# Attention, hard routing and soft routing in one kernel: factors by column halves, a new order for the last two experts' slot logits, a reload in two pieces and five output waves

**Profiler page.** How to read it: one execution, slowest core, us unless ns; L and a number is a source line. 1 busy time by engine, 2 the same in 40 slices (tenths; PEclk the granted TensorE clock), 3 DMA queues, 4 the chain that set the end, 5 groups by cost and what they waited for, 6 DMA issues and landing times.

```text
span 310.5 us, 6921 instructions
## 1 busy us (share of the span) xinstructions
PE 262.7 (85%) x2652; PEld 208.4 (67%) x2652; DVE 210.6 (68%) x864; ACT 89.9 (29%) x214; POOL 91.8 (30%) x110
## 2 busy tenths in 40 slices
PE   8999999424334599999899899999999999999892
PEld 3999999422223377777677687687778777775381
DVE  4685689977988968888878888888884100943113
ACT  1521354100000022242252251351352443643132
POOL 6001020000004401552551641642645472032600
PEclk9999999955555579999999999999999999999997
DMA  7999942220030040140140130131133312010027
GB/s 250 414 418 426 417 172 70 68 87 1 0 135 20 20 137 0 38 144 3 38 144 6 36 135 11 39 109 37 38 100 112 106 41 79 0 76 7 9 76 287
DMA packets 14272, 33.43 MB, mean 108 GB/s; under 512 B 2720, under 2 KB 8096, under 8 KB 13216
## 3 DMA queue, kind: packets, MB, share of 16 engines
q1 hardware_dynamic: 11680, 30.20, 26.5%
q0 software_dynamic: 2560, 2.79, 3.6%
HBM read 26.86 MB, written 6.13 MB: 106 GB/s over the span
## 4 chain that ended last, share of the span: by engine, by line
PE 60%; DVE 17%; POOL 9%; issue 6%; DMA 5%; ACT 2%; DVEq 0%; POOLq 0%; ACTq 0%
PE psum L545 16%; PE psum L553 14%; POOL kq_sb L388 9%; PE psum L443 5%; DMA kq_sb<-x_by_token,tokens 5%; PE psum L572 4%; PE psum L636 3%; PE psum L426 3%; PE psum L458 3%; DVE feats L1181 2%; PE psum L582 2%; DVE feats L995 2%; DVE x L1094 1%; PE psum L595 1%; PE psum L758 1%
## 5 line engine op out<-in xcount | busy, mean ns | idle before, releaser
L388 POOL DMA_INDIRECT kq_sb<-x_by_token,tokens x40 | 41.3, 1032 | 106.8 <-DVE tokens L1160 91.3
L870 ACT ACTIVATE v_flat<-psum 128x544 f32<-128x544 f32 x64 | 39.9, 624 | 89.7 <-PE psum L545 89.7
L402 POOL DMA_INDIRECT slot_logits_by_token<-kq_sb,tokens x40 | 40.1, 1002 | 56.8 <-ACT kq_sb L898 24.0
L1181 DVE TENSOR_TENSOR feats<-digit_pad,steps 128x640 bf16<-128x640 int16 (+1 forms) x86 | 43.3, 537 | 0.3
L545 PE MATMUL psum<-kq_sb 128*128 128x272 f32 x128 | 39.8, 427 | 1.5 <-ACT kq_sb L863 0.9
L636 PE MATMUL psum<-mask_pad,feats 128*128 128x32 bf16 (+1 forms) x490 | 22.3, 179 | 20.9 <-DVE feats L1181 18.0
L553 PE MATMUL psum<-v_flat,kq_sb 128*128 128x272 f32 x128 | 38.9, 417 | 0.0
L545 PE MATMUL psum<-kq_sb,v_flat 128*128 128x272 f32 x128 | 37.5, 406 | 0.9 <-ACT kq_sb L915 0.7
L636 PEld LDWEIGHTS psum<-mask_pad,feats 128*128 128x128 bf16 x490 | 19.3, 99 | 27.9 <-DVE feats L1181 12.8
L553 PE MATMUL psum<-v_flat 128*128 128x272 f32 x128 | 37.6, 409 | 0.0
L545 PEld LDWEIGHTS psum<-kq_sb 128*128 128x128 f32 x128 | 23.0, 198 | 5.5 <-issue 2.4
(11 more groups left out here) (248 smaller groups left out, 444.8 us busy)
## 6 DMA issues: line engine op xcount, KB each, us to landing
u_sb<-u SPq DMA_DIRECT2D x8, 1024.0 KB, 19.5
kq_sb<-wts SPq DMA_DIRECT2D x8, 512.0 KB
v_flat<-wts SPq DMA_DIRECT2D x8, 512.0 KB, 4.5
kq_sb<-kT SPq DMA_DIRECT2D x4, 512.0 KB, 5.7
v_flat<-v SPq DMA_DIRECT2D x4, 512.0 KB, 7.8
kq_sb<-qT SPq DMA_DIRECT2D x4, 512.0 KB, 10.0
x_by_token<-x SPq DMA_DIRECT2D x4, 512.0 KB, 3.2
out<-x SPq DMA_DIRECT2D x2, 768.0 KB, 3.9
```

The source lines that it names most:

```text
L388: pool.indirect_dma_start(out=xg[0:rows, b, :], out_offset=None, in_=x_dram, in_offset=bass.IndirectOffsetOnAxis(ap=tokens[0:rows, which, ...
L402: pool.indirect_dma_start(out=l2_dram, out_offset=bass.IndirectOffsetOnAxis(ap=tokens[0:rows, which, b:b + 1], axis=0), in_=l2_now[0:rows, ...
L870: act.activation(hT[:, f % 2].rearrange("p (b t) -> p b t", b=2), psum[:, 2 + 2 * (f % 2):4 + 2 * (f % 2), 0:HALF], ACT.Relu)\
L1181: dve.tensor_tensor(above[:, a * P:z * P].rearrange("p (g j c) -> p g j c", j=shape[2], c=side), digit_pad[:, a * side:z * side].rearrange ...
```

**Starting point.**

| what | us |
|---|---|
| time, median of 3 runs | 312.59 (311.59 to 312.97) |
| time of the profiled execution | 312.27 |
| span of the profiled execution | 310.5 |
| PE busy in the span | 262.7 (85%) |
| DVE busy | 210.6 (68%) |
| ACT busy | 89.9 (29%) |
| GpSimd busy | 91.8 (30%) |
| stretch 20 to 40: PE, DVE, ACT busy | 20.00, 12.24, 5.08 |
| stretch 40 to 55: PE, DVE, ACT busy | 14.57, 14.28, 6.38 |
| stretch 120 to 240: PE, DVE busy | 114.78, 97.39 |

**Reference program.**

```python
# 1: attention; q, k, v are (4, 4, 1088, 32), S1 and S2 are (8, 32)
phi(x) = outer(S1 x, S2 x)                 # 64 features for each token and head
num = phi(q) @ (phi(k).T @ v); den = phi(q) @ sum(phi(k)) + 1e-6
x = (num / den) as (4352, 128)             # one row per token
# 2: hard routing
logits = x @ w_gate                        # (4352, 8)
assigned = greedy over the sorted logits, at most 544 tokens an expert
for e in range(8): y[assigned == e] = relu(x[...] @ w1[e]) @ w2[e]     # 128 -> 1024 -> 128
# 3: soft routing, 4 slots for each of 8 experts
l = y @ phi                                # (4352, 32)
d = softmax over tokens of l; slot_input = d.T @ y
slot_out[e] = relu(slot_input[e] @ w1[e]) @ w2[e]
out = softmax over slots of l @ slot_out   # (4352, 128)
```

**Change tried.** Five things change.

- Factors: instead of one matmul per tile with the tile as the stationary operand, the 64-column projection is stationary and half a group (up to 512 tokens) is the moving operand. The two halves of a group go to partitions 0 to 63 and 64 to 127 of one bank. ACT copies the bank to `abT`, PE turns it back with one transpose per pair of tiles, and ACT copies the result as before, all in one bank. The copies and transposes are ordered one group ahead.
- Network output: `yT` is copied as two halves, the first once its own sum over the chunks is complete.
- Last turn: its logits come first, in matmuls of their own into PSUM, where DVE reads them; its rows are turned later. The exponentials of the token softmax come ahead of the column factors' own. Some small matmuls without use for the result (`keep_warm`) are gone.
- Slot logits of the seventh expert get a block of their own (`l2_next`), the bulk rows are those of five turns and are loaded and normalised one network sooner, and the last reload comes in two pieces on two semaphores.
- Output: five waves instead of four; stores of the odd waves are issued by ACT, the others by SyncE; of the last wave's four banks DVE copies three.

```diff
-OUT_WAVES = ((0, 1), (1, 4), (4, 7), (7, PER_QUAD))
+OUT_WAVES = ((0, 1), (1, 2), (2, 4), (4, 6), (6, PER_QUAD))
 YW = D + 2
+BULK = PHASES - 2
...
+ABT_BANK = (0, 6)
...
+        l2_next = e3[:].rearrange("p e t -> p (e t)")[:, 0:BLOCKS * SLOTS].rearrange("p (b s) -> p b s", s=SLOTS)
...
+        LAST_WAVE = len(OUT_WAVES) - 1
+        BY_SCALAR = [n for n, (w, q, _) in enumerate(OUT_BANKS) if q == 1 or q == 3 and w < LAST_WAVE]
...
+            sp.wait_ge(S["l2_scattered"], 16 * BLOCKS * BULK)
+            sp.dma_start(l2t[:, 0:TILES], l2_rows).then_inc(S["l2_loaded"], 16)
             load_expert(PHASES, 1, PHASES + 1)
 
-            sp.wait_ge(S["l2_scattered"], 16 * BLOCKS * (PHASES - 1))
-            sp.dma_start(l2t[:, 0:TILES], l2_rows).then_inc(S["l2_loaded"], 16)
             sp.wait_ge(S["rows_ready"], 1)
             sp.dma_start(l2_rows, l2t[:, 0:TILES]).then_inc(S["rows_stored"], 16)
             sp.wait_ge(S["rows_stored"], 16)
             sp.wait_ge(S["l2_scattered"], 16 * TURN_TILES)
-            sp.dma_start(l2t[:, 0:TILES], l2_rows).then_inc(S["l2_loaded"], 16)
+            first = 4 * len(QUAD_BANKS[0])
+            sp.dma_start(l2t[:, 0:first], l2_rows[:, 0:first]).then_inc(S["c_loaded"], 16)
+            sp.dma_start(l2t[:, first:TILES], l2_rows[:, first:]).then_inc(S["c_loaded_later"], 16)
...
+                if w % 2 == 0:
+                    first, end = 4 * a, min(4 * z, TILES)
+                    sp.wait_ge(S["out_copied_v"], 3 + 2 * w if w == LAST_WAVE else 2 * w + 2)
+                    sp.wait_ge(S["out_copied_a"], 1 + 2 * w if w == LAST_WAVE else 2 * w + 2)
+                    sp.dma_start(out_rows[:, first:end], o_sb[:, first:end]).then_inc(S["stored"], 16)
...
-                if turn < PHASES - 1:
+                if turn < BULK:
                     pool.wait_ge(S["l2_now_copied"], turn + 1)
                 else:
                     pool.wait_ge(S["rows_stored"], 16)
-                    pool.wait_ge(S["now_ready"], turn - PHASES + 2)
+                    pool.wait_ge(S["now_ready"], turn - BULK + 1)
+                source = l2_next if turn == PHASES - 1 else l2_now
                 pool.sem_inc(S["pool_passed"], 1)
                 for b, rows in enumerate(rows_of):
                     pool.indirect_dma_start(
                         out=l2_dram, out_offset=bass.IndirectOffsetOnAxis(ap=tokens[0:rows, which, b:b + 1], axis=0),
-                        in_=l2_now[0:rows, b, :], in_offset=None).then_inc(S["l2_scattered"], 16)
-                pool.wait_ge(S["l2_scattered"], 16 * BLOCKS * turn + 16 * BLOCKS)
-                pool.sem_inc(S["l2_sent"], 1)
+                        in_=source[0:rows, b, :], in_offset=None).then_inc(S["l2_scattered"], 16)
+                if turn < PHASES - 1:
+                    pool.wait_ge(S["l2_scattered"], 16 * BLOCKS * turn + 16 * BLOCKS)
+                    pool.sem_inc(S["l2_sent"], 1)
...
-                    pe.wait_ge(S["ab_copied"], n - 1)
+                    pe.wait_ge(S["abt_copied"], n)
                 src = (kT_sb, qT_sb)[which]
-                for j, t in enumerate(KGROUPS[g]):
-                    mm = pe.matmul(psum[:, n % 2, j * 64:(j + 1) * 64], src[:, t * P:(t + 1) * P], wab[:],
-                                   start=True, stop=True)
+                a, k = KGROUPS[g][0], len(KGROUPS[g]) // 2
+                for half in range(2):
+                    mm = pe.matmul(psum[64 * half:64 * half + 64, ABT_BANK[n == 1], 0:k * P], wab[:],
+                                   src[:, (a + half * k) * P:(a + half * k + k) * P], start=True, stop=True)
+                mm.then_inc(S["abt_ready"], 1)
+
+            def turn_factors(n):
+
+                which, g = abg[n]
+                pe.wait_ge(S["abt_copied"], n + 1)
+                if n >= 1:
+                    pe.wait_ge(S["ab_copied"], n)
+                else:
+                    pe.wait_ge(S["consts"], 2)
+                for c in range(len(KGROUPS[g]) // 2):
+                    mm = pe.transpose(psum[:, 1, c * P:(c + 1) * P], abT[:, n % 2, c * P:(c + 1) * P], ident[:])
                 mm.then_inc(S["ab_ready"], 1)
...
+            turn_factors(0)
+            factors(2)
+            turn_factors(1)
             for g in range(NG):
-                factors(g + 2)
+                turn_factors(g + 2)
+                factors(g + 3)
                 keys_values(g)
...
-                        factors(NG + 2 + (2 * u) // AB_GROUP)
+                        turn_factors(NG + 2 + (2 * u) // AB_GROUP)
+                    if (2 * u) % AB_GROUP == 2 and NG + 3 + (2 * u) // AB_GROUP < 2 * NG:
+                        factors(NG + 3 + (2 * u) // AB_GROUP)
                     turn_q(u)
...
+                elif f == CHUNKS - 1:
+                    mm.then_inc(S["first_half_done"], 1)
...
+            def last_logits():
+
+                pe.wait_ge(S["y_copied"], EXPERTS)
+                for b in range(BLOCKS):
+                    if b == BLOCKS - 1:
+                        pe.wait_ge(S["y_padded"], 1)
+                    mm = pe.matmul(psum[:, 2, b * SLOTS:(b + 1) * SLOTS], yT[:, b * P:(b + 1) * P], phi_sb,
+                                   start=True, stop=True)
+                mm.then_inc(S["logits_ready"], 1)
+
+            def last_rows():
+
+                for b in range(BLOCKS):
+                    bank, at_col = (4, b * P) if b < BLOCKS - 1 else (5, 0)
+                    mm = pe.transpose(psum[:, bank, at_col:at_col + P], yT[:, b * P:(b + 1) * P], ident)
+                    if b >= BLOCKS - 2:
                         mm.then_inc(S["out_rows_ready"], 1)
 
             def turn_rows(k):
...
-            products(PHASES, 0, 14)
+            products(PHASES, 0, 12)
             turn_maxima(0, 0)
-            products(PHASES, 14, 20)
+            products(PHASES, 12, 16)
             spread_maxima(0, 1)
-            products(PHASES, 20, len(PRODUCTS))
+            products(PHASES, 16, len(PRODUCTS))
             pe.wait_ge(S["yt_copied"], PHASES + 1)
-            slot_inputs(0, 0, 0, EARLY, 0, 8)
-            outputs(PHASES)
-            slot_inputs(0, 0, 0, EARLY, 8, 20)
+            slot_inputs(0, 0, 0, EARLY, 0, 4)
+            last_logits()
+            slot_inputs(0, 0, 0, EARLY, 4, 11)
             turn_maxima(1, 3)
-            slot_inputs(0, 0, 0, EARLY, 20, 27)
+            last_rows()
+            slot_inputs(0, 0, 0, EARLY, 11, 15)
             spread_maxima(1, 6)
-            slot_inputs(0, 0, 0, EARLY, 27, EARLY)
-            keep_warm(2, 2)
+            slot_inputs(0, 0, 0, EARLY, 15, EARLY)
             pe.wait_ge(S["yt_copied"], EXPERTS + 1)
             slot_inputs(1, 7, EARLY, TURN_TILES, EARLY, TURN_TILES)
-            keep_warm(2, 3)
 
             pe.wait_ge(S["part_ready"], 1)
             pe.matmul(psum[:, 0, 0:SLOTS], si_part[:, 0:D], rel[:, 0:SLOTS], start=True, stop=True)\
                 .then_inc(S["sit_summed"], 1)
             pe.matmul(psum[:, 1, 0:YW - D], rel[:], si_part[:, D:YW], start=True, stop=True).then_inc(S["sums_ready"], 1)
-            keep_warm(7, 3)
 
             pe.wait_ge(S["sit_ready"], 1)
...
-            pe.wait_ge(S["l2_loaded"], 32)
-            pe.wait_ge(S["l2t_padded"], 1)
-            for n, quads in enumerate(QUAD_BANKS):
-                for j, g in enumerate(quads):
-                    mm = pe.transpose(psum[:, (3, 5, 2)[n], j * P:(j + 1) * P],
+            def turn_weights(n):
+
+                for j, g in enumerate(QUAD_BANKS[n]):
+                    mm = pe.transpose(psum[:, (3, 5, 7)[n], j * P:(j + 1) * P],
                                       l2_quads[:, g], ident[:])
                 mm.then_inc(S["c_turned"], 1)
-            keep_warm(7, 3)
-
+
+            pe.wait_ge(S["c_loaded"], 16)
+            pe.wait_ge(S["l2t_padded"], 1)
+            turn_weights(0)
             pe.wait_ge(S["so8_ready"], 1)
             pe.matmul(psum[:, 6, 0:P], so_sel[:], so8[:], start=True, stop=True).then_inc(S["so_turned"], 1)
-            keep_warm(7, 3)
+            pe.wait_ge(S["c_loaded_later"], 16)
+            turn_weights(1)
+            turn_weights(2)
             pe.wait_ge(S["so_copied"], 1)
-            pe.wait_ge(S["c_copied"], 3)
+            pe.wait_ge(S["c_copied"], 1)
             for n in range(0, len(OUT_BANKS), 2):
+                if n == 4:
+                    pe.wait_ge(S["c_copied"], 3)
...
-                act.copy(ab[:, n % 2, 0:k].rearrange("p t h j r -> p (t h j r)"),
-                         psum[:, n % 2, 0:k * 64]).then_inc(S["ab_copied"], 1)
+                act.copy(ab[:, n % 2, 0:k].rearrange("p (s c) h j r -> p s c (h j r)", s=2),
+                         psum[:, 1, 0:k * 64].rearrange("p (c s f) -> p s c f", s=2, f=64)).then_inc(S["ab_copied"], 1)
+
+            def copy_abt(n):
+                which, g = abg[n]
+                k = len(KGROUPS[g]) // 2
+                act.wait_ge(S["abt_ready"], n + 1)
+                if n >= 2:
```

(112 more changed lines are left out.)

12 lines of the change are left out of this document (3 added, 9 removed).

**Estimate beforehand.** PE's chain was taken to bound up to about 40 us, and a serial run of PE, ACT and DVE steps after the last network; 312.6 - 1.0 - 0.5 - 2.1 = 309.0 us, range 306.8 to 311.5.

**Effect.** The kernel now needs 1.5% less time.

The changed kernel took 306.98 us (median of 4 runs, 306.73 to 308.89) against 312.32 us for the kernel before in the same session (4 runs, 311.59 to 312.97): a ratio of 0.985 with a 95% interval of 0.981 to 0.989. On the chip of a later session the same two kernels gave 308.10 us (6 runs) and 311.95 us (15 runs), a ratio of 0.988 with an interval of 0.985 to 0.991. So the change is worth 3.9 us there and 5.3 us in the first comparison; the two intervals overlap. The forecast was 3.6 us and 309.0 us, with a range of 306.8 to 311.5; the first comparison's 306.98 us lies just inside it.

The account below looks back on a forecast made before the run.

Parts of the forecast that it names:

- the factors: Start, up to about 40 us: side-by-side 512-column matmuls save 3.4 us of PE, less for the longer path; counted 1.0 us.
- the network ends: Output copy of 0.62 us becomes two, the first under PE's last product: about 0.2 us each for three networks, 0.5 in all.
- the start of the output: Behind the last network: reload starts 0.8 us sooner and, with its first piece earlier, output begins about 2.1 us sooner.
- the tail: After the last network: earlier logits about 0.9 us, exponentials and fillers 1.2 us; output begins about 2.1 us sooner.
- the longer path: Factor pipeline: one more 0.585 us ACT copy and a transpose, PE's first groups wait for ACT, DVE full from 40 us.
- the strongest way to the other side: Factor pipeline stalls PE 2 us or more, scatter and reload chain does not move: 313.5 us; chance of slower 0.06.
- the earlier logits: Tail: logits no longer wait for all ten records of 1.64 us and ACT's copies; about 0.9 us.
- the exponentials' order and the fillers: Before the slot network: last exponentials ahead of the column factor's and fillers dropped give another 1.2 us.
- the 1.13 us of turning all tiles: At the slot network's end, level with the reload before the change: turning all tiles took 1.13 us.
- The stores over two queues: Output stores: spread over two queues but moving the same bytes; no gain counted.
- The bulk rows one network sooner: Bulk rows: have slack where they move; no gain or cost in the sum.

**Why the prediction was right, and what made up the measured gain.**

The forecast was 309.0 us, in a range of 306.8 to 311.5. Measured were 306.98 us, near the edge of that range, and 308.10 us in a later session. The main cause of the measured gain is the stretch behind the last network. From the end of the last network to the first store's issue it took 21.4 us before and 18.6 us in both traces of the changed kernel, 2.8 us less. Two parts of it were put back and measured. With the logits, the exponentials' order and the fillers before the slot network as before, the slot network ended 17.67 us behind the last network instead of 16.11. With the reload, the turning of the weights and the fillers there as before, the first store came 3.56 us behind the slot network instead of 2.48. The timed medians of these two kernels lie 0.9 and 2.3 us above the changed kernel's (the second by ratios, with an uncertainty of over 1 us), the first inside intervals that overlap, so the sizes of both parts rest on the traces.

The forecast sum was 1.0 us for the factors, 0.5 for the network ends and 2.1 for the start of the output, 3.6 us and 309.0 us. The total held partly by luck: the factors were rated 0.6 us too high and the tail 0.7 us too low, and the two errors cancel. Point by point:

- **The factors, forecast 1.0 us, measured about 0.4.** The reasoning held in its first half: two 512-column matmuls with 64 output columns each run side by side. Four records took 1.08 us with their tail, where eight tiles had taken 1.77. An estimate for the two one after the other, from two products of 272 columns over the full array that take 0.92 us in the networks, is 1.7 us. The Trainium skill, "TensorE: Matmul & The Clock Gate", section "Packing small matmuls — row/col tiling", says that matmuls which fill only part of the array can be placed in it by position and run concurrently; the trace agrees, with that 1.08 us. The other half, the longer path, was still rated too low. The forecast saved 3.4 us of PE's work, and from 8 to 40 us PE now idles for 2.43 us where it did not idle before. 1.62 us of that is one wait for ACT's copy of the second group, and in ACT's order a copy of values of 1.05 us stands ahead of this copy; what another order would give was not tried. So of the strongest way to the other side, in which PE stalls for 2 us or more at the start, the stall came true, but the shorter factors paid for it. From the first factor matmul to the search it took 52.5 and 52.7 us with the old factors and 52.1 to 52.5, mostly 52.1, with the new, in six traces.
- **The network's output in two copies, forecast 0.5 us for three networks.** From the last list to the last network's end it takes 39.4 us before and 38.9 to 39.2 in the seven traces after, about 0.3 us; the split copy was not put back alone. The copy on the path went from 0.62 to 0.40 us. In the turns of the search it was forecast to bring nothing and none can be seen: there PE waits for the gathered rows first (0.70 to 1.38 us of idle time before each of five of them in the trace before, 0.66 to 1.05 after).
- **The start of the output, forecast 2.1 us sooner behind the last network.** It was too small by 0.7 us, measured by the first store's 2.8. The forecast put all of it ahead of the slot network's end (0.9 for the earlier logits, 1.2 for the exponentials' order and the fillers) and trusted the reload to keep up. Ahead of that end only 1.76 us came: 0.8 for the order and the fillers, another 0.76 for the logits once the fillers are there, both measured by putting them back, and 0.2 that is the size of the split copy. The term that was mis-sized is the step behind the slot network, which was put at nothing, although the forecast names the 1.13 us of turning all tiles there: the output now needs only the first bank of turned weights and no fillers, its first matmul comes 1.45 us behind the slot network instead of 2.58, and the first store 2.48 instead of 3.51. The reload did keep up, and the other half of that strongest rival, that the scatter and reload chain would not move, failed: the first piece was issued 12.4 us behind the last network instead of 13.4, took 2.7 us and was there 0.9 us before the slot network's end. With one piece instead, the landing fell level with that end and the chain had no wait on it, so these traces show no gain from the pieces themselves; the order behind them is worth the 1.1 us. There is little room: in the trace with the old factors the second piece took 4.2 us to land instead of 3.0 and held the first store back by 0.3 us.
- **The stores over two queues, forecast nothing.** From the first store's issue to the end it took 7.8 us before and 7.9 to 8.0 after; the waves and the second issuing engine were not put back alone. The Trainium skill, "DMA: Bandwidth & Descriptors", section "Issuing engines are not separate DMA queues", says that transfers from any issuing engine share the same 16 engines; the traces agree, with 401 and 409 GB/s in two stretches of 2 us (300 to 304 us) while the stores of two issuers run, and 418 GB/s with SyncE alone before (306 to 308 us). One trace, with the old factors, took 9.1 us there, with nothing changed in that part: each of its stores took 0.6 to 1.3 us longer to land; why is open.
- **The bulk rows one network sooner, forecast to have slack.** No wait on them stands in the chain of either trace. The scatter of the seventh expert's logits now ends before the last network does (its last issue at 276.2 us, the network's end at 278.5), where it ran level with it (280.8 and 281.3). That gives the earlier last logits their room; it was read from the traces and not tried alone.

**Why the first comparison showed 5.3 us and not 3.6.** The intervals of the two comparisons overlap, so part of this can be chance of the timings alone. In the traces it has a place. The spans of the two traces are 5.4 us apart, and 2.2 us of that lie in two stretches that no part put back moved. The 16 warm-up matmuls at the start, the same in both kernels, took 6.47 us in the one trace of the kernel before and 4.96 to 6.13 in seven traces of the changed kernel and its variants. From 2 to 6 us PE starts four of them per us in the trace before; in the first trace of the changed kernel it is seven between 5 and 6 us. The Trainium skill, "TensorE: Matmul & The Clock Gate", Part 1, section "What's actually happening", says that the number of matmuls at the lower clock varies from run to run of one kernel; the lengths here agree, although the granted clock reads 1.00 in those rows. The second stretch is the search from the first to the last list: 146.5 us before, 145.5 and 146.3 in two traces of the changed kernel, 145.7 to 146.4 in five variants of it. About half of the first difference goes with the clock. In the search's first part the granted clock is 0.50 (1.2 GHz), and it goes back to 1.00 only in the first network, while PE is busy throughout. This came 17.3 us behind the first list in the trace before and 16.2 in the first trace after:

```profile
110.00:112.00 2.00, 2.00 (x11) 1.28 (x10) 0.79 (x6) 0.14 (x1) 0.00 (x0) 0.50 0.88 223
112.00:114.00 2.00, 2.00 (x8) 1.56 (x8) 1.90 (x6) 0.48 (x1) 0.00 (x0) 0.81 0.79 309
```

```profile
110.00:112.00 2.00, 2.00 (x11) 1.51 (x9) 1.69 (x5) 0.62 (x1) 0.00 (x0) 0.96 0.94 379
```

Over all eight traces, ordered by that time (15.7, 16.0, 16.2, 16.4, 16.7, 17.2, 17.3 and 17.3 us), the first turn, from the first list to the second, lasts 25.68, 25.87, 26.02, 26.06, 26.12, 26.45, 26.51 and 26.51 us: the later the rise, the longer the turn. So 0.5 us of the search's 1.0 us go with the moment at which the clock rose. That is a relation in eight traces; no run set this moment alone. The other turns together take 120.0 us before and 119.5 to 120.3 in the seven traces after, so nothing there sets the kernel before apart. Timed again in another session, the gain was 3.9 us, with an interval of 2.7 to 4.6. The forecast parts add up to 3.2 to 3.6 us by the traces, so it was the sum that held. With only one trace of the kernel before, a few tenths of a us remain open.

**What to carry to other kernels.**

Free time on the engine that bounds a stretch is worth only what the longer path to it leaves: ask which copy the engine waits for next. Where two chains meet, here the slot network and the reload, look at which lands last after the change, and start the consumer as soon as the first part that it needs is ready. Where a second copy is put into a pipeline, look at what stands ahead of it in its engine's order. Cut several traces at the same marks before a difference between two of them is put down to the change.

**What was not expected of the hardware.**

In this kernel the fillers could go only because the rest kept PE busy. In the changed kernel PE was busy for 1.88, 1.90, 1.79 and 1.26 us of four successive stretches of 2 us behind the last network, and the clock stayed at 1.00. With the last logits made the old way and no fillers it was busy for 1.72 and 1.17 us of the two stretches ahead of the fall, its longest idle time being 0.98 us, and the granted clock fell to 0.50 for about 6.8 us; the stretch to the slot network's end grew from 16.1 to 19.5 us, of which the logits' later start explains 0.64. With the eight fillers, 2.0 us of PE work, and the old order of the exponentials back as well, the clock stayed at 1.00 and the stretch took 17.7 us. In the kernel that does not need them, the fillers and the old order together cost 0.8 us.

The other surprise is how much one moment of the clock moves a comparison: in eight traces it rose 15.7 to 17.3 us behind the first list, with a first turn of 25.7 to 26.5 us, in kernels that are the same in that part.
